# Attention and two MLPs: the next exponential moved between two roundings, and the output halves added by GpSimd

## What was changed

ScalarE's order within a tile becomes: round the first half, next exponential, round the second half. TensorE puts the scores of two tiles ahead between the transposes of the two halves; VectorE subtracts the second half of the tile before just ahead of this tile's first half. For each group ScalarE copies all 128 rows of the bank to SBUF (o_raw), a transfer of SyncE moves the other 64 rows to the partitions of the head (o_part), and GpSimd, not VectorE, adds the two into o_sum. TensorE's next group waits for the copy, no more for the sum. The final product is written over o_sum, so the tile xf is gone. The diff, cut:

```diff
             def move(dst, src, slot):
                 sp.dma_start(dst.bitcast(fp32), src.bitcast(fp32)).then_inc(head_in[slot], 16)
+            def move_part(n):
+                hd = n // NG
+                sp.wait_ge(raw_ok, n + 1)
+                sp.dma_start(o_part[head_rows(hd), n % 2, :], o_raw[other_rows(hd), n % 2, :]).then_inc(part_in[n % 2], 16)
             def place_q(hd):
                 slot, rows = hd % SLOTS, head_rows(hd)
                 if hd < 2:
...
                 place_q(2 * p)
                 if more:
                     load_k(p + 1)
+                if p > 1:
+                    move_part(4 * p - 5)
                 place_k(2 * p)
                 place_q(2 * p + 1)
                 place_k(2 * p + 1)
+                move_part(4 * p - 4)
                 place_bits(2 * p)
+                move_part(4 * p - 3)
                 place_bits(2 * p + 1)
                 if more:
                     load_v(p + 1)
+                move_part(4 * p - 2)
+            for n in range(GROUPS - 5, GROUPS):
+                move_part(n)
             for b in range(B):
                 odd = CHUNKS * b % 2
                 with sp.Fori(1, F1 // 2) as i:
...
                                         rinv[:, p % 2].rearrange("p h t -> p t h").unsqueeze(3).to_broadcast([P, NT, 2, D]),
                                         1.0, 1.0, ALU.mult, ALU.mult).then_inc(wide_ok, 1)
+            def x_sum(n):
+                hd, hf = divmod(n, NG)
+                rows = head_rows(hd)
+                pool.wait_ge(raw_ok, n + 1)
+                pool.wait_ge(part_in[n % 2], 16 * (n // 2) + 16)
+                if hd > 1:
+                    pool.wait_ge(xlo_ok, 2 * (hd // 2 - 1) + hf + 1)
+                nc.gpsimd.tensor_tensor(o_sum[rows, hf, :], o_raw[rows, n % 2, :], o_part[rows, n % 2, :],
+                                        ALU.add).then_inc(osum_ok, 1)
+                pool.wait_ge(osum_ok, n + 1)
             def x_cut(p, hf):
                 pool.wait_ge(xf_ok, 2 * p + hf + 1)
                 cols = half(hf)
-                cut(x_hi[:, p, cols], x_lo[:, p, cols], xf[:, hf, :]).then_inc(xlo_ok, 1)
+                cut(x_hi[:, p, cols], x_lo[:, p, cols], o_sum[:, hf, :]).then_inc(xlo_ok, 1)
             def cut_w_lo(i, base):
...
             q_cut(1)
             for p in range(PAIRS):
                 if p > 0:
+                    if p + 1 < PAIRS:
+                        pool.wait_ge(q_split, p + 1)
+                    x_sum(4 * p - 2)
                     widen(p - 1)
                 if p + 1 < PAIRS:
                     k_cut(p + 1)
+                if p > 0:
+                    if p + 1 < PAIRS:
+                        pool.wait_ge(k_split, p + 1)
+                    else:
+                        pool.wait_ge(wide_ok, p)
+                    x_sum(4 * p - 1)
+                    x_cut(p - 1, 0)
+                if p + 1 < PAIRS:
                     v_cut(p + 1)
                 if p > 0:
-                    for hf in range(2):
-                        x_cut(p - 1, hf)
+                    x_cut(p - 1, 1)
+                x_sum(4 * p)
+                x_sum(4 * p + 1)
                 if p + 2 < PAIRS:
                     q_cut(p + 2)
+            x_sum(GROUPS - 2)
             widen(PAIRS - 1)
+            pool.wait_ge(wide_ok, PAIRS)
+            x_sum(GROUPS - 1)
             for hf in range(2):
                 x_cut(PAIRS - 1, hf)
...
                                      bias=rbias[:, u, 0:1], scale=rbias[:, u, 1:2],
                                      accum_out=rsum[:, p % 2, s // NT, s % NT:s % NT + 1]).then_inc(exp_ok, 1)
-            def move_part(n):
-                hd = n // NG
+            def take_group(n):
                 act.wait_ge(av_ok, n + 1)
                 if n >= 2:
                     act.wait_ge(osum_ok, n - 1)
-                nc.scalar.activation(o_part[head_rows(hd), n % 2, :], psum[other_rows(hd), OUT_BANK, 0:HALF],
-                                     ACT.Copy).then_inc(part_ok, 1)
+                nc.scalar.activation(o_raw[:, n % 2, :], psum[:, OUT_BANK, 0:HALF], ACT.Copy).then_inc(raw_ok, 1)
             def cut_w_hi(i, base, done=None, count=0):
...
             exps(0)
             for g in range(TILES):
                 read_unit(("P", g, 0))
-                read_unit(("P", g, 1))
                 if g + 1 < TILES:
                     exps(g + 1)
+                read_unit(("P", g, 1))
                 for unit in extras(g):
                     if unit[0] in ("q", "k"):
                         read_unit(unit)
                 if g % GROUP == GROUP - 1 and g >= 2 * GROUP - 1:
-                    move_part(g // GROUP - 1)
-            move_part(GROUPS - 1)
+                    take_group(g // GROUP - 1)
+            take_group(GROUPS - 1)
             act.wait_ge(xlo_ok, X_DONE)
...
                 nc.vector.tensor_scalar(bits[:, half(hf)], psum[:, bank(("b", p, hf)), 0:HALF], thr[:, :], gain[:, :],
                                         ALU.is_gt, ALU.mult).then_inc(bits_ok, 1)
-            def x_sum(n):
-                hd, hf = divmod(n, NG)
-                rows = head_rows(hd)
-                if hd > 1:
-                    dve.wait_ge(xf_ok, 2 * (hd // 2 - 1) + hf + 1)
-                dve.wait_ge(part_ok, n + 1)
-                nc.vector.tensor_tensor(o_sum[rows, hf, :], psum[rows, OUT_BANK, 0:HALF], o_part[rows, n % 2, :],
-                                        ALU.add).then_inc(osum_ok, 1)
             def x_full(p, hf):
                 dve.wait_ge(ring_full, UNIT_AT["R", p, hf] + 1)
                 dve.wait_ge(osum_ok, 4 * p + 2 + hf + 1)
-                if p > 0:
-                    dve.wait_ge(xlo_ok, 2 * (p - 1) + hf + 1)
-                nc.vector.tensor_tensor(xf[:, hf, :], psum[:, bank(("R", p, hf)), 0:HALF], o_sum[:, hf, :],
+                nc.vector.tensor_tensor(o_sum[:, hf, :], psum[:, bank(("R", p, hf)), 0:HALF], o_sum[:, hf, :],
                                         ALU.mult).then_inc(xf_ok, 1)
             def other_unit(unit):
...
                 if g > 0:
                     for unit in extras(g - 1):
                         other_unit(unit)
-                if g % GROUP == 0 and g >= 2 * GROUP:
-                    x_sum(g // GROUP - 2)
+                if g > 0:
+                    prob_lo(g - 1, 1)
                 prob_lo(g, 0)
-                prob_lo(g, 1)
                 if g + 2 < TILES:
                     row_max(g + 2)
                 if g % STEPS == 0 and g > 0:
...
                     row_bias(g + 2)
                 if g % STEPS == 0 and g > 0:
                     row_inverse(g // STEPS - 1)
+            prob_lo(TILES - 1, 1)
             row_sums(PAIRS - 1)
-            x_sum(GROUPS - 2)
             row_inverse(PAIRS - 1)
-            x_sum(GROUPS - 1)
             for unit in LAST_UNITS:
                 other_unit(unit)
...
                     ins = nc.tensor.transpose(u[:, n * P:n * P + P], tile, ident[:, :])
                 ins.then_inc(ring_full, 1)
+            def turned_probs(g, hf):
+                u = open_unit(("P", g, hf))
+                transposes(u, [prob[:, g % 2, t_cols(n)] for n in range(3 * hf, 3 * hf + 3)])
             def turned(unit):
                 kind, p, hf = unit
...
                     pe.wait_ge(lo_ok, 2 * g + 1)
                     if n > 0:
-                        pe.wait_ge(osum_ok, n)
+                        pe.wait_ge(raw_ok, n)
                 elif third == 1:
                     pe.wait_ge(lo_ok, 2 * g + 2)
...
             for g in range(TILES):
                 pe.wait_ge(exp_ok, g + 1)
-                for hf in range(2):
-                    u = open_unit(("P", g, hf))
-                    transposes(u, [prob[:, g % 2, t_cols(n)] for n in range(3 * hf, 3 * hf + 3)])
+                turned_probs(g, 0)
                 if g + 2 < TILES:
                     scores(g + 2)
+                turned_probs(g, 1)
                 if g >= GROUP:
                     values(g // GROUP - 1, g % GROUP)
                 for unit in extras(g):
```

More of the change, by code:

```diff
@@ L135, in moe_attention_kernel @@
         r_wide = sb("r_wide", [P, NT, 2, D], stack=att)
+        o_raw = sb("o_raw", [P, 2, HALF], stack=att)
         o_part = sb("o_part", [P, 2, HALF], stack=att)
         o_sum = sb("o_sum", [P, 2, HALF], stack=att)
-        xf = sb("xf", [P, 2, HALF], stack=att)
         pr_both = r_wide[:, 0:2].rearrange("p t h d -> p t (h d)")
@@ L184, in moe_attention_kernel @@
         av_ok = sem("av_ok")
-        part_ok = sem("part_ok")
+        raw_ok = sem("raw_ok")
+        part_in = [sem(f"part_in{n}") for n in range(2)]
         osum_ok = sem("osum_ok")
```

## What the kernel has to compute

```python
q_bits = (einsum('bhsd,dk->bhsk', q, proj) > 0)      # k_bits alike
mask = q_bucket[:, :, :, None] == k_bucket[:, :, None, :]
scores = where(mask, matmul(q, k.T) / sqrt(64), -1e9)
attn = exp(scores - max(scores)); attn /= sum(attn) + 1e-9
x = matmul(attn, v)                                  # heads side by side: 1536 x 512
g = x @ w_gate                                       # 512 x 1536
x = (g * sigmoid(g) * (x @ w_val)) @ w_out
h = x @ w_in                                         # 512 x 2048
out = (maximum(h, 0) + alpha * minimum(h, 0)) @ w2_out
```

## Baseline

| what | value |
|---|---|
| median of 3 runs | 855.71 us (855.63 to 856.56) |
| profiled execution, its own time | 856.38 us |
| its span in the trace | 854.6 us |
| busy: PE / DVE / ACT / POOL | 96% / 62% / 45% / 36% |
| VectorE busy, 180 to 220 us (attention) | 36.91 of 40.00 us |
| ScalarE busy, same stretch | 33.12 of 40.00 us |
| GpSimd busy, same stretch | 14.85 of 40.00 us |
| granted TensorE clock, same stretch | 1.00 |

### One profiled run, no edit

One profiled execution on the slowest core, in us unless ns is written; L12 is line 12 of the kernel. 1 busy time (PEld: TensorE's weight loads), 2 busy tenths in 40 slices (PEclk: granted clock), 3 DMA queues, 4 the chain that ended last, 5 costly groups with the idle time before them and its releaser, 6 DMA issues.

```text
span 854.6 us, 13061 instructions
## 1 busy us (share of the span) xinstructions
PE 822.7 (96%) x4656; PEld 768.9 (90%) x4656; DVE 527.5 (62%) x766; ACT 386.6 (45%) x673; POOL 311.6 (36%) x188
## 2 busy tenths in 40 slices
PE   4899999999998999999999999999999999999998
PEld 3788889889887999999988989999999999899896
DVE  2889999999998578780044434347878303443433
ACT  2687887887887343432222222234344222222222
POOL 3323433432411445454432323234545533232231
PEclk8799999999999999999999999999999999999999
DMA  9935635635520021212122122142121222221212
GB/s 212 204 83 126 148 82 119 148 84 116 112 57 1 25 71 52 68 37 74 56 75 74 52 71 68 42 148 74 49 74 37 62 61 74 74 65 57 74 37 75
DMA packets 99667, 68.76 MB, mean 80 GB/s; under 512 B 31921, under 2 KB 87729, under 8 KB 99633
## 3 DMA queue, kind: packets, MB, share of 16 engines
q1 hardware_dynamic: 97824, 67.34, 29.9%
q10 hardware_dynamic: 1808, 0.98, 0.5%
HBM read 45.10 MB, written 3.15 MB: 56 GB/s over the span
## 4 chain that ended last, share of the span: by engine, by line
PE 85%; ACT 9%; DVE 3%; DMA 1%; issue 1%; SPq 0%
PE psum L1024 22%; PE psum L1026 22%; PE psum L1025 22%; PE psum L902 8%; PE psum L977 5%; ACT prob L535 4%; ACT pt_hi L509 4%; PE psum L953 2%; PE psum L956 2%; DVE negmax L687 1%; DVE pt_lo L680 1%; DMA kb<-bits 1%; DMA raw_k<-k 1%; DVE o_sum L726 0%; PE psum L925 0%
## 5 line engine op out<-in xcount | busy, mean ns | idle before, releaser
L458 POOL TENSOR_TENSOR w_lo<-w_raw,w_hi 128x1024 fp32r<-128x1024 f32 x74 | 177.4, 2398 | 270.1 <-ACT w_hi L559 270.1
L1024 PE MATMUL psum<-x_hi,w_hi 128*128 128x384 f32 x640 | 214.7, 335 | 1.7 <-DVE gf L850 1.7
L1026 PE MATMUL psum<-x_hi,w_lo 128*128 128x384 f32 x640 | 214.2, 335 | 0.0
L1025 PE MATMUL psum<-x_lo,w_hi 128*128 128x384 f32 x640 | 214.0, 334 | 0.0
L559 ACT ACTIVATE w_hi<-w_raw 128x1024 fp32r<-128x1024 f32 x74 | 78.4, 1060 | 173.2 <-PE psum L1026 173.1
L821 DVE RECIPROCAL expg<-expg 128x768 f32<-128x768 f32 x24 | 118.9, 4953 | 40.0 <-ACT expg L599 40.0
L1024 PEld LDWEIGHTS psum<-x_hi,w_hi 128*128 128x128 f32 x640 | 120.1, 188 | 4.4 <-issue 2.3
L1025 PEld LDWEIGHTS psum<-x_lo,w_hi 128*128 128x128 f32 x640 | 120.2, 188 | 1.3
L1026 PEld LDWEIGHTS psum<-x_hi,w_lo 128*128 128x128 f32 x640 | 120.1, 188 | 0.0
L680 DVE TENSOR_TENSOR pt_lo<-psum,pt_hi 128x384 fp32r<-128x384 f32 x192 | 98.0, 552 | 16.6 <-ACT pt_hi L509 15.5
L848 DVE TENSOR_SCALAR neg<-psum,alpha_c 128x384 f32<-128x384 f32 x64 | 39.3, 614 | 103.6 <-PE psum L1026 103.6
(11 more groups left out here) (93 smaller groups left out, 1230.9 us busy)
## 6 DMA issues: line engine op xcount, KB each, us to landing
w_raw<-moe_w_in SPq DMA_DIRECT2D x30, 256.0 KB, 2.8
w_raw<-moe_w_out SPq DMA_DIRECT2D x30, 256.0 KB, 2.9
w_raw<-moe_w_gate SPq DMA_DIRECT2D x24, 256.0 KB, 3.0
w_raw<-moe_w_val SPq DMA_DIRECT2D x24, 256.0 KB, 3.3
w_raw<-moe_w_out SPq DMA_DIRECT2D x32, 192.0 KB, 2.6
ka<-tk_hi SPq DMA_DIRECT2D x30, 192.0 KB
raw_k<-k SPq DMA_DIRECT2D x16, 192.0 KB, 3.3
raw_v<-v SPq DMA_DIRECT2D x8, 384.0 KB, 3.4
```

The costliest lines, as they stand in the source:

```text
L458: nc.gpsimd.tensor_tensor(w_lo[:, slot, :], w_raw[:, slot, :], w_hi[:, slot, :].bitcast(fp32), ALU.subtract).then_inc(wlo_ok, 1)
L1024: nc.tensor.matmul(dst, ah, bh, start=first and n == 0, stop=False)
L1025: nc.tensor.matmul(dst, ah, bl, start=False, stop=False)
L1026: ins = nc.tensor.matmul(dst, al, bh, start=False, stop=last and n == len(pairs) - 1)
```

## Expected

VectorE, nearly full, was taken as the floor at some 2.37 us a tile, limiting a 36 us gross gain to 10.5 us net. 855.7 - 10.5 + 0.5 is about 845.7 us; predicted 845.5 us, range 834 to 857.

## Measured

Change in run time: +0.57%.

The changed kernel takes 860.58 us (860.17 to 861.24) against 855.70 us: a ratio of 1.0057 (95% interval 1.0047 to 1.0068), slower by 4.9 us. The profiled execution of it spans 859.1 us.

A forecast was written before the change was run, and what follows sets the result against it.

The forecast's parts named there:

- The bare cycle: Attention stage, ScalarE and TensorE handing one tile back and forth: 2.48 us a tile, to drop to some 2.1 us.
- VectorE's floor: Attention stage: VectorE's remaining work, some 2.37 us a tile, 0.19 us below today, or 18 us in 96 tiles.
- The extra units and the ring buffer: Attention stage: TensorE's extra units and the ring, waiting for the second half's subtraction one step later, keep part of the gain.
- net gain: Attention stage: what was taken as left of the gain, 0.11 us a tile, 10.5 us net.
- the unlikely case (0.18): Slower, chance 0.18: late subtraction stalls TensorE's ring 0.5 us on 64 extra units, late transfers stall copies; about 859 us.
- 36 us of gain: Attention stage: gross gain over 96 tiles from the shorter bare cycle, the second rounding running inside ScalarE's 0.59 us gap.
- TensorE's wait for the sum between groups: Between groups in attention: becomes a wait for the ScalarE copy alone, counted inside the 0.11 us a tile.
- The longer end: End of attention: transfer and GpSimd add, some 3 us, delay the first gate exponential; charged 0.5 us as TensorE already runs.

## Afterwards

### Why the prediction was wrong: TensorE came to wait for VectorE's late subtraction

The forecast was 845.5 us; it came to 860.6, slower than the 855.7 of before.

The main cause: with the exponential between the two roundings, the subtraction of a tile's second half, which frees the bank that TensorE needs next, comes a step later on VectorE, and there it stands behind other work. The weight loads of TensorE's transposes waited 27.4 us for it and 11.1 us for the exponential, where before they waited 26.0 us for the exponential and no wait for the subtraction shows. With the two things that made VectorE late taken away the wait for the subtraction was 0.3 us and the kernel 27.2 us faster, 833.4 us.

Those two things:

- VectorE served the extra units (hash bits, final products) ahead of the subtraction, against the order in which the ring had been filled. With the subtraction put first the kernel took 848.3 us, 12.3 less, and the wait was 12.9 us.
- GpSimd held two small SBUF-to-SBUF instructions of VectorE up: the bias, which is also what the next exponential needs, and the step ahead of the inverse of the row sums. A bias of 0.16 us that met a GpSimd subtraction ended only with it (189.51 and 189.50 us). The bias rows took 39.2 us in place of 21.0, the step ahead of the inverse 5.5 in place of 1.3. With the row maximum in PSUM, so that the bias read one SBUF operand, every bias took 0.22 us and the kernel 843.9 us, 16.7 less. The exponentials, which had waited 26 times for a bias (14.1 us, 3.8 of them ahead of the first tile), then waited for the first tile's alone (5.2 us).

Point by point:

- "The bare cycle drops to some 2.1 us": right as the bare cycle. Where no q or k was prepared, most exponentials followed each other after 2.11 us. Over the whole run only 12 of 95 did so within 2.2 us, and even with both delays taken away TensorE, then busy throughout, took 2.42 us a tile in the stretch read.
- VectorE's floor, "the change takes out only the 4.4 us of sums", while the other 53.2 us of rows stay as they are: this step failed. The rows that stayed didn't keep their length. Over the run 17.8 us of sums left VectorE and 22.4 us came back as waiting inside the bias and the step ahead of the inverse; its busy time rose from 527.5 to 530.2 us. That GpSimd could touch VectorE was not in the sum. Only part of it is owed to the new adds: of 35 bias rows held up, 12 ended with an add, the others with work that GpSimd did before too; the six long steps ahead of the inverse all met an add. The profile of before had the hint: a bias of 0.16 us that took 0.46 us at 184.57 and ended at 185.03, when GpSimd's subtraction from 183.19 to 185.01 ended.

```profile
183.19 1.82 POOL L405 TENSOR_TENSOR tq_lo<-tq,tq_hi 128x768 fp32r<-128x768 f32 x1
...
184.57 0.46 DVE L695 SCALAR_TENSOR_TENSOR rbias<-negmax 128x2 f32<-128x2 f32 x1
```

- The extra units and the ring buffer would keep part of the gain and leave 0.11 us a tile: the mechanism was named, its size was missed. The forecast gave it what lies between its floor and its net gain, 0.19 - 0.11 = 0.08 us a tile or some 8 us; the subtraction's place behind the extra units alone cost 12.3 us. That place was put down only as the unlikely case (0.18), which came closest in kind. That its 859 us lie so near the measured 860.6 is in part luck: it had 32 us of stalls and 7 us of late transfers against 36 us of gain, and no long bias rows. Late transfers stalled no copy: ScalarE's copies of the changed kernel waited 5.5 us, all of it for TensorE's matmuls.
- TensorE's wait for the sum between groups would become one for the copy alone: right, and worth much in the new order. With the sum left on VectorE the new order took 866.9 us, and 858.5 us with the subtraction first, where TensorE then waited 18.3 us for the sum.
- The longer end was charged at 0.5 us: it cost 1.8 us. (With that 0.5 the forecast's own sum comes to 845.7, not 845.5.) From the last inverse to the first up-projection were 2.88 us before (277.45 to 280.33) and 4.72 us after (280.51 to 285.23). The forecast had looked at the gate exponential, behind TensorE's first up-projection; but the widening of the inverse sums now stands on GpSimd behind an add that waits for its transfer, and TensorE waits for the widening. The timeline of the changed kernel:

```profile
280.51 0.23 DVE L751 RECIPROCAL rinv<-rinv 128x12 f32<-128x12 f32 x1
...
282.64 0.99 POOL L472 TENSOR_TENSOR o_sum<-o_raw,o_part 64x384 f32<-64x384 f32 x1 [4.70 <-DMA o_part<-o_raw]
...
283.71 0.83 POOL L459 TENSOR_SCALAR r_wide<-rinv 128x768 f32<-128x768 f32 x1
...
284.60 0.88 PE L931 MATMUL psum<-ident,r_wide 128*128 128x128 f32 x6 [1.74 <-POOL r_wide L459]
...
285.23 0.42 PE L1056 MATMUL psum<-x_hi,w_hi 128*128 128x384 f32 x1
```

The two parts of the change don't add: the order alone costs 11.2 us, the moved sum alone nothing that shows, and both 4.9 us. In the new order the moved sum is worth 866.94 - 860.58 = 6.4 us. In the old order the long bias rows came early enough: the exponentials waited for one only once, at the start, against 26 times in the changed kernel. How much of their cost the work taken off VectorE made good there was not isolated.

### What to carry to other kernels

When a step moves later in one engine's queue, look at which buffer it frees and for whom, and serve a ring in the order in which it was filled. Before work is moved to GpSimd, look on VectorE for short instructions that end exactly when a GpSimd instruction ends: part of their busy time is waiting. More work on GpSimd made more of it here (21.0 us of bias before, 36.9 with the sums moved alone), and so did a new order with the same work (27.5). Keeping one operand of the bias in PSUM took that wait away.

### What the runs showed of the hardware

An SBUF-only instruction of VectorE, the bias with two elements a lane, took up to 1.05 us in the changed kernel instead of 0.16 us when a GpSimd instruction was under way: all 35 that took over 0.25 us ended within 0.03 us of the end of one. The subtractions, which read one operand from PSUM and one from SBUF, ran beside the same GpSimd work at 495 to 558 ns. The Trainium skill, "SBUF — State Buffer", section "Who interferes with whom", says that "A DVE instruction with two SBUF inputs contends with a GpSimd instruction that reads SBUF", and that one with at most one SBUF input, outside the two-port modes, does not. The traces of the bias agree with both: with two SBUF inputs it took 0.146 to 1.05 us, and 220 to 223 ns once it read one SBUF input and PSUM, beside GpSimd work too. The step ahead of the inverse reads one SBUF operand and was held up all the same (0.90 us at 191.23, against 0.16); whether it ran in a two-port mode no run here shows.
